# Narrower read matmuls, paired attention steps and a reordered prologue in a fused attention and MLP kernel

**Trace summary.** One profiled execution on the slowest core, in us unless ns is written; L12 is line 12 of the kernel. 1 busy time (PEld: TensorE's weight loads), 2 busy tenths in 40 slices (PEclk: granted clock), 3 DMA queues, 4 the chain that ended last, 5 costly groups with the idle time before them and its releaser, 6 DMA issues.

```text
span 1223.5 us, 18948 instructions
## 1 busy us (share of the span) xinstructions
PE 1208.8 (99%) x7052; PEld 1042.0 (85%) x7052; DVE 751.6 (61%) x1058; ACT 548.5 (45%) x854; POOL 222.9 (18%) x327
## 2 busy tenths in 40 slices
PE   8989999999999999999999999999999999999998
PEld 6757777778878788898899988999889998889997
DVE  5646555566858665384678645787356983567632
ACT  6753434342423322234655455554455554555422
POOL 0000000026968788670000000000000000000000
PEclk9999999999999999999999999999999999999999
DMA  9965353538777855648676776767767677666697
GB/s 308 314 223 159 126 185 124 157 113 269 233 251 249 277 212 207 249 150 275 195 257 183 216 226 195 257 183 217 228 192 233 211 215 226 193 207 186 191 305 298
DMA packets 159539, 265.95 MB, mean 217 GB/s; under 512 B 20960, under 2 KB 47584, under 8 KB 157408
## 3 DMA queue, kind: packets, MB, share of 16 engines
q1 hardware_dynamic: 141856, 247.79, 63.8%
q10 hardware_dynamic: 17600, 17.04, 4.0%
HBM read 196.61 MB, written 68.16 MB: 216 GB/s over the span
## 4 chain that ended last, share of the span: by engine, by line
PE 94%; DVE 2%; DMA 2%; SPq 1%; issue 1%; ACT 1%; ACTq 0%; DVEq 0%
PE acc L1485 26%; PE acc L1362 15%; PE ab L1374 14%; PE ab L1467 14%; PE att L1467 11%; PE att L1306 2%; PE acc L1347 2%; PE ab L1518 2%; PE acc L1534 2%; DMA raw_p<-in_w 1%; PE att L1277 1%; PE att L1260 1%; PE att L1297 1%; PE ab L1384 1%; PE ab L1260 1%
## 5 line engine op out<-in xcount | busy, mean ns | idle before, releaser
L1485 PEld LDWEIGHTS acc<-ring,slot 128*128 128x128 f32 x2688 | 323.2, 192 | 0.3
L1485 PE MATMUL acc<-ring,slot 128*128 128x256 f32 x2688 | 323.3, 283 | 0.0
L1362 PE MATMUL acc<-mid,wb 128*128 128x512 f32 (+1 forms) x864 | 200.5, 381 | 0.2 <-DVE mid L1090 0.2
L1143 DVE SCALAR_TENSOR_TENSOR slot<-keep,slot 128x1024 fp32r<-128x1024 f32 x112 | 137.2, 1225 | 99.6 <-ACT slot L861 99.6
L1374 PE MATMUL ab<-at,sw 128*128 128x512 f32 x768 | 194.1, 397 | 1.3 <-ACT stage_a L771 1.3
L1467 PE MATMUL ab<-xc,ring 128*128 128x512 f32 x768 | 190.6, 389 | 0.1
L861 ACT ACTIVATE slot<-keep 128x1024 fp32r<-128x1024 f32 x112 | 118.8, 1061 | 145.2 <-PE acc L1485 145.1
L1362 PEld LDWEIGHTS acc<-mid,wb 128*128 128x128 f32 x864 | 154.3, 188 | 31.2 <-issue 1.8
L1374 PEld LDWEIGHTS ab<-at,sw 128*128 128x128 f32 x768 | 140.2, 188 | 38.0 <-issue 7.8
L1467 PEld LDWEIGHTS ab<-xc,ring 128*128 128x128 f32 x768 | 143.8, 188 | 30.0 <-ACT x2a L874 0.3
L1467 PE MATMUL att<-xc,ring 128*128 128x512 f32 x576 | 146.2, 389 | 0.0
(11 more groups left out here) (124 smaller groups left out, 1319.1 us busy)
## 6 DMA issues: line engine op xcount, KB each, us to landing
ring<-combos SPq DMA_DIRECT2D x512, 256.0 KB, 2.8
combos<-comb_out SPq DMA_DIRECT2D x64, 512.0 KB, 3.2
raw<-sw_scratch SPq DMA_DIRECT2D x232, 64.0 KB, 2.0
sw_scratch<-stage_a ACTq DMA_DIRECT2D x39, 256.0 KB, 4.3
xR<-in_x SPq DMA_DIRECT2D x8, 1024.0 KB, 6.5
x_scratch<-ystage SPq DMA_DIRECT2D x8, 1024.0 KB, 4.8
xT<-in_x_t SPq DMA_DIRECT2D x7, 1024.0 KB, 7.8
sw_scratch<-stage_b ACTq DMA_DIRECT2D x25, 256.0 KB, 3.7
```

The costliest lines, as they stand in the source:

```text
L1143: dve.scalar_tensor_tensor(here[:, :, 1, :], g[:, 2 * j:2 * j + 2], 1.0 / 6.0, here[:, :, 0, :].bitcast(F32), ALU.mult, ALU.subtract).then ...
L1362: last = pe.matmul(acc[:, o, 0:cols], w, r, start=m == 0 and i == 0, stop=m == MA - 1 and i == 2)
L1485: last = pe.matmul(dst, w, r, start=fresh and k == 0 and o % 2 == 0 and nth == 0, stop=k == MA - 1 and nth == 2, skip_group_check=True)
```

**Timings so far.**

| | us |
|---|---|
| median of three runs | 1223.46 (1222.92 to 1224.51) |
| time of the profiled execution | 1225.26 |
| its span | 1223.5 |
| TensorE matmuls busy | 1208.8 (99%) |
| TensorE weight loads busy | 1042.0 (85%) |
| VectorE busy | 751.6 (61%) |
| ScalarE busy | 548.5 (45%) |
| GpSimd busy | 222.9 (18%) |
| chain that ended last | PE 94%, DVE 2%, DMA 2% |
| granted TensorE clock | 0.999 of full |

**Computes.**

```python
scale = 1.0 / np.sqrt(D)
a = softmax(scale * x @ state^T)          # over the 32 states, per head
xread = a @ state
a2 = softmax(scale * state @ x^T)         # over the 512 positions
sread = a2 @ x                            # 32 x 64 per head
z = concat([xread, sread], axis=2)        # 544 rows per batch, heads side by side
h = (z @ w1) * (z @ w2) @ w3
y = h @ w_out
g = y @ w_in
out = (g * clip(g + 3, 0, 6) / 6) @ w_out2
```

**Patch.** Three things change. A read matmul moves only the 64 softmax columns of its own two heads, and VectorE takes its blocks from a result of half the width. In the slots, steps of kind tscores, texp, sread and tprob of group 0 wait for the slot of group 1, and both are done there, one after the other, on each of TensorE, ScalarE and VectorE. In the prologue, the first states are loaded by a DMA issued on ScalarE's queue instead of SyncE's; x, the states of batch 0, the second states and the reads stand at other places of SyncE's order, and the second states' conversion and the first "sw" units come one fold later.

```diff
--- before.py
+++ after.py
@@ -268,7 +268,7 @@
                     yield "unit", ("w3", f + 1)
                     if f + 1 < MA:
                         yield "unit", ("wout", f + 1)
-                    if f in (-1, 8):
+                    if f in (-1, 9):
                         yield "states", int(f > 0)
                     yield "unit", ("wp", f + 1)
                 if f < 0:
@@ -286,7 +286,7 @@
                 yield "store", 2 * f
                 yield "store", 2 * f + 1
 
-                for v in {10: (0,), 11: (1,), 12: (2,), 13: (3,), 15: (4, 5)}.get(f, ()):
+                for v in {11: (0,), 12: (1,), 13: (2,), 14: (3,), 15: (4, 5)}.get(f, ()):
                     yield "unit", ("sw", v)
 
         FIRST = [arg for what, arg in prologue() if what == "unit"]
@@ -427,6 +427,13 @@
 
             return (x2a[:, 0:2, :], x2a[:, 0:2, :], x2a[:, 0:2, :], x2b[:, 2:4, :],
                     x2b[:, 0:2, :], x2a[:, 2:4, :], x2a[:, 0:2, :])[i]
+
+        def together(i):
+
+
+            if i is None or STEPS > i >= G and i % G < G - 1:
+                return ()
+            return range(i - G + 1, i + 1) if G <= i < STEPS else (i,)
 
         def split3(w, x, w_at=slice(None), x_at=slice(None)):
 
@@ -513,21 +520,19 @@
                     dst = st_raw[h2 * D:(h2 + 1) * D, gb, :].rearrange("p (k c) -> p k c", c=P)
                     sp.dma_start(dst, by_half[h2]).then_inc(states_in[gb], DMA)
 
-            load_to("wout", 0)
-            load_states(0)
             load_to("wout", 2)
             sp.wait_ge(zeroed, 1)
             load_x(0)
             load_states_of(0)
-            load_to("w3", MA)
+            load_to("wp", MA)
             load_states(1)
-            load_to("wp", MA)
+            load_to("wp", MA + 1)
             load_reads(0)
-            load_to("w3", FOLDS - 2)
+            load_to("wp", MA + 4)
             next_states(0)
-            next_reads(0)
             load_x(1)
             load_to("sw", HELD - 1)
+            next_reads(0)
             wait_pieces(PIECES)
             for w in range(4):
                 load_w(w)
@@ -753,6 +758,10 @@
                 act.wait_ge(raw_full[w % RAW], PARTS * DMA * (2 * t + w // RAW + 1))
                 hi_of(act, raw[:, w % RAW, :], kind, n)
 
+            by_half = state_g[0].rearrange("d (k y c) -> y d k c", y=2, c=P)
+            for h2 in range(2):
+                dst = st_raw[h2 * D:(h2 + 1) * D, 0, :].rearrange("p (k c) -> p k c", c=P)
+                act.dma_start(dst, by_half[h2]).then_inc(states_in[0], DMA)
             u = 0
             for what, arg in prologue():
                 if what == "states":
@@ -760,7 +769,8 @@
                     act.activation(states[arg][:, 0, :], st_raw[:, arg, :], ACT.Copy)\
                         .then_inc(states_hi, 1)
                 elif what == "step":
-                    step(arg, 0, 0)
+                    for i in together(arg):
+                        step(i, 0, 0)
                 elif what == "unit":
                     first_unit(u)
                     u += 1
@@ -780,9 +790,7 @@
 
             def steps(t, par, m, js):
 
-                for i in (step_of(3 * m + j) for j in js):
-                    if i is None:
-                        continue
+                for i in (i for j in js for i in together(step_of(3 * m + j))):
                     if i < STEPS:
                         step(i, t + 1, 1 - par)
                     elif isinstance(t, int) and t in LATE and i - STEPS < LATE[t][1] - LATE[t][0]:
@@ -1026,7 +1034,7 @@
 
                     dve.wait_ge(filled[i % 2], nth)
                     dst = sreadT.rearrange("p k (b n) -> p k b n", n=NS)
-                    own = bank[:, 0:3 * P].rearrange("p (k c) -> p k c", k=2)
+                    own = bank[:, 0:P].rearrange("p (k c) -> p k c", k=2)
                     for h2 in range(2):
                         rows = slice(h2 * D, (h2 + 1) * D)
                         last = dve.tensor_copy(dst[rows, 2 * g:2 * g + 2, u, :],
@@ -1070,8 +1079,8 @@
                     n = MA * t + m
                     q = m % 2
                     if attention:
-                        for i in (step_of(3 * m), step_of(3 * m + 1)):
-                            if i is not None and i < STEPS:
+                        for i in (*together(step_of(3 * m)), *together(step_of(3 * m + 1))):
+                            if i < STEPS:
                                 step(i, t + 1, 1 - par)
                     dve.wait_ge(a_copied, n + 1)
                     dve.wait_ge(b_done, n + 1)
@@ -1090,9 +1099,9 @@
                     dve.tensor_tensor(mid[:, q, 1, 0:cols], left[:, q, 0:cols],
                                       mid[:, q, 0, 0:cols].bitcast(F32), ALU.subtract)\
                         .then_inc(ab_lo, 1)
-                    i = step_of(3 * m + 2)
-                    if attention and i is not None and i < STEPS:
-                        step(i, t + 1, 1 - par)
+                    for i in together(step_of(3 * m + 2)) if attention else ():
+                        if i < STEPS:
+                            step(i, t + 1, 1 - par)
                     if isinstance(t, int) and t == B:
                         for what, i in X_TAIL_DVE.get(m, ()):
                             (x_rest if what == "lo" else x_add)(0, i)
@@ -1303,8 +1312,10 @@
                     for k in range(2):
                         heads = (2 * g + k) * P
                         for j in range(SJ):
-                            last = pe.matmul(bank[:, k * P:(k + 1) * P], xR[:, j, heads:heads + P],
-                                             e2T[:, g, j * P:(j + 1) * P], start=j == 0,
+                            own = j * P + k * 2 * NS
+                            last = pe.matmul(bank[:, k * 2 * NS:(k + 1) * 2 * NS],
+                                             xR[:, j, heads:heads + P],
+                                             e2T[:, g, own:own + 2 * NS], start=j == 0,
                                              stop=j == SJ - 1)
                 elif kind == "tprob":
                     pe.wait_ge(soft_ready, G * u + g + 1)
@@ -1318,7 +1329,8 @@
                 pe.transpose(att[:, 0, 0:P], ident[:, :], ident[:, :])
             for what, arg in prologue():
                 if what == "step":
-                    step(arg, 0)
+                    for i in together(arg):
+                        step(i, 0)
                 elif what == "scores":
                     scores(arg)
                 elif what == "piece":
@@ -1394,7 +1406,8 @@
                     if i is None:
                         return
                     if i < STEPS:
-                        step(i, t + 1)
+                        for j in together(i):
+                            step(j, t + 1)
                     elif isinstance(t, int) and t in LATE and i - STEPS < LATE[t][1] - LATE[t][0]:
                         if i % 2 == 0:
                             for par_ in range(2):
```

**Estimate beforehand.** TensorE, busy 1208.8 of 1223.5 us, was taken to bound the kernel. 1223.5 - 10.8 (reads) - 3 (steps together) + 1 (new waits) - 1 (prologue) = 1209.7, given as 1209.5 us, range 1203 to 1218.

**After the run.** New time over old: 0.9972, so close to no change.

The changed kernel takes 1220.79 us (median of 8, 1220.08 to 1221.84) against 1224.43 us before (median of 8, 1222.92 to 1228.67): ratio 0.9972, interval 0.9958 to 0.9985. It is 3.6 us faster, where 14 us were forecast, and it scatters less: 1.8 us between the extremes instead of 5.8. The profiled execution took 1220.08 us with a span of 1218.3 us; TensorE's matmuls were busy for 1206.1 us of it, the weight loads for 1042.1 us (1042.0 before).

The account below looks back on a forecast made before the run.

Parts of the forecast that it names:

- The reads: Float32 state reads on TensorE: 64 moving columns instead of 128 save 42 ns on each of 256 records, 10.8 us.
- sentence for the other side: Weight loading, not columns, sets the reads' 106 ns, so they save nothing; this alone near 1220 us, no separate chance given.
- Steps together: Paired attention steps in eight batches: 32 fewer data type changes on TensorE at 0.09 us, about 3 us saved.
- the price of a change of data type: On TensorE, six matmuls after four transposes run 0.11 us long, put down to the switch of data type.
- The charge of 1 us for new waits on VectorE: VectorE gets two steps' work at once, up to some 4 us, mostly covered by TensorE's other work; 1 us lost.
- The start of the prologue: First weight issued about 1.3 us earlier, so TensorE's 1.4 us wait should mostly go; counted as 1 us saved.

**Why the prediction was wrong.**

The main cause of the measured gain is the order of the loads at the prologue's end: with one line moved in the kernel before, so that the 1 MB of x for the next batch's reads is loaded behind the last weight units, the kernel took 1220.86 us against 1226.33 us (ratio 0.9962, interval 0.9948 to 0.9976), as much as the whole change gives (0.9972, 0.9958 to 0.9985). The forecast was 1209.5 us, 14 us faster; the kernel came out at 1220.8 us, 3.6 us faster. The kernel did get faster, but mostly for a reason that the prediction did not count, so the right direction is largely luck.

- **The reads, forecast at 10.8 us: worth nothing.** This is the step that failed. From 106 ns a record with 128 moving columns the prediction took it that a float32 record needs two column times per column, so that half the columns would give back 42 ns for each of 256 records. With the narrower reads alone the kernel took 1226.18 us against 1226.33, and the step stayed at 1.71 us for 16 records. What spaces these float32 records is the load of 128 weight columns for each: with 64 weight columns and the same moving columns 32 records took 2.01 us, 63 ns each instead of 109. The section on LDWEIGHTS in "TensorE: Matmul & The Clock Gate" of the Trainium skill gives a load time of the number of weight columns over 1.2, in ns, which would be an estimated 107 ns for 128 and 53 for 64; the spacing of the records agrees for 128 (106 to 109 ns) and lies 10 ns above it for 64 (63 ns). The possibility stood in the prediction as its sentence for the other side, with a time near 1220 us, and was given too little weight. The read rows alone fitted both readings, as 128 columns were moved and 128 loaded, but the trace of the kernel before held the case that tells them apart: the eight float32 records of a batch's scores move 512 columns each over 64 weight columns and take 1.87 us, 234 ns a record. Two column times per column would be 454 ns, twice the 227 ns of a 512-column float32r matmul.
- **Steps together, forecast at 3 us less 1 us for waits: about nothing.** The 0.11 us by which six matmuls run longer behind four transposes was read as the price of a change of data type. It is mostly the transposes' own time: four of them and what they add behind are 0.36 + 0.11 = 0.47 us, and the eight of a pair are 0.79 + 0.10 = 0.89 us (266.31 to 267.10 us in the changed kernel, then 1.46 us for six matmuls that take 1.36 among their like). The second four cost 0.42 us, 105 ns each, so the change of data type is worth about 0.05 us and not 0.09 or more. With the pairs alone the time from one batch to the next fell from 52.12 to 51.95 us, 1.2 us over seven batches. The charge of 1 us for new waits on VectorE was about right in size, but the wait came in the prologue and not in the blocks. TensorE waits there for 1.49 us at 38 us for a low part that VectorE makes behind two softmax steps; as a wait of 0.78 us at the next fold goes, 0.78 us are lost. What the pairs gain in the blocks about pays for that: with the order of the loads alone the kernel took 1220.62 us, with all three changes 1220.79 us.
- **The start of the prologue, forecast at 1 us: given back within 10 us.** The 1.4 us wait for the first weight unit did go, and the first piece starts at 8.85 us instead of 9.63. But the first fold (a product of w3 and w_out) starts 0.9 us later, since the unit of w_out that ScalarE converts for it arrives later (converted at 5.07 instead of 4.15 us), and a later piece waits 0.87 us for a copy that stands behind a late unit in ScalarE's order. The scores of batch 0 start at 18.73 us in both traces.
- **The end of the prologue, not forecast: all of the gain.** The prediction took its 1.4 us from a view of TensorE's waits. The same view had a longer line, 2.9 us for a copy of ScalarE at 72.6 us, and the prediction did not follow it. ScalarE stood for 5.92 us on a 256 KB weight unit that had been issued behind two loads of 1 MB and took 10.5 us to arrive. With one megabyte less in front it took 8.2 us (the load for the reads issued last) or 7.6 us (the next batch's other copy of x issued earlier and the load for the reads left in place, ratio 0.9973), and TensorE no longer waited in either. The wait cost more than its 2.9 us: TensorE's clock was granted at 0.50 from 78 to 80 us, and the work from the end of that wait to the start of block 0, the first batch's round of products, took 9.82 us (75.55 to 85.37) against 7.98 us in the changed kernel. The wait and the slow clock together moved block 0 by 4.8 us, of which 0.87 us had been lost earlier; 3.92 us were left.

The single executions fit this. Of 28 of the kernel before whose clock is on record, the 5 with a mean granted clock of 1.000 took 1222.03 to 1223.42 us, and the 14 with 0.996 or 0.997 took 1226.06 to 1229.22 us (0.003 of 1224 us would be an estimated 3.7 us). Of 28 executions of kernels in which the wait is gone (the one with 64-column weights left aside), 27 had 0.999 or 1.000, and all took 1219.76 to 1223.12 us. This suggests that the wait costs its own time in every execution and that the lower clock behind it costs more in some, which would also be why the kernel before scatters more. In the traces that still have the wait it was 1.7, 2.9 and 3.9 us long. That the clock fell behind it is seen in the profiled executions with 2.9 and 3.9 us and not shown for the others.

The section "Issuing engines are not separate DMA queues" in "DMA: Bandwidth & Descriptors" of the Trainium skill says that loads issued by different engines share the same DMA engines. By that, putting the first states on ScalarE's queue spares SyncE's issue time only; the trace agrees so far: SyncE's first w1/w2 unit was issued at 1.66 us instead of 3.01, while the states, although issued some 0.9 us sooner, were converted at 6.74 us instead of 6.43, no earlier than before.

What stays open: the traces of the profiled executions differ by 5.2 us in span and the medians by 3.6. Block 0's start accounts for 3.9 us of the traces, the pairs for 0.7 us more up to the last scores (411.68 against 407.05 us, 4.63 in all), and 0.6 us falls behind them. Some 0.5 us of that is a wait of TensorE in the last stage, 0.74 us before and 0.23 us after the change, whose cause no run here shows.

**What to carry to other kernels.**

Before narrowing the moving side of a matmul, ask whether its columns or its weight load set the spacing of the records. Here 128 weight columns cost 106 to 109 ns whether 128 or 64 columns were moved. Records of the same type with other counts of columns, in the same trace, can tell the two apart; when the load sets the spacing, shrink or share the stationary side.

Follow the longest wait of the bound engine to the DMA at its end before counting anything else, and look at what was issued in front of that DMA. Here a megabyte that nobody needed yet, ahead of a small unit that ScalarE waited for, cost 2.3 to 2.9 us of landing time, and then the clock that TensorE lost after it had stood.

The gap to the next record's start undercounts a group of short records by part of its last one (0.36 us for four transposes that cost 0.47); judge a regrouping by the time of a whole round, and look for what the bunched work delays on the other engines, in the prologue too.

**What the runs showed of the hardware.**

Float32 records with 128 weight columns were spaced 106 to 109 ns apart whether they moved 128 or 64 columns; with 64 weight columns and 64 moving ones the spacing was 63 ns. Float32 records with 64 weight columns and 512 moving ones were spaced 234 ns apart, about one column time of a float32r product (227 ns for 512 columns) per column; this was at the full clock, and at granted clocks of 0.50 to 0.83 the same eight records took 3.07 us instead of 1.87. The program's 8 matmuls of a read step are 16 records in each case, with 16 weight loads. After TensorE had stood for 2.92 us its granted clock was 0.50 of full from 78 to 80 us; in the kernel with pairs alone, which stood 1.7 us at the same place, the granted clock of every stretch from 68 to 86 us was 1.00. In the kernel with the narrower reads alone, which stood 3.95 us there, it was 0.50 from 78 to 80 us again.
